# Attention scores of two token tiles made in one row of products, and both masked in VectorE's even step

### What does this kernel compute?

```python
scores = scale * np.matmul(q, k.transpose(0, 1, 3, 2))
mask_local = (rel >= 0) & (rel < stride)
mask_strided = (rel >= 0) & (pos[None, :] % stride == pos[:, None] % stride)
scores = np.where(masks[None, :, :, :], scores, -1000000000.0)
attn = np.exp(scores - np.max(scores, axis=-1, keepdims=True))
attn = attn / (np.sum(attn, axis=-1, keepdims=True) + 1e-09)
x = np.matmul(attn, v)              # then to (batch, seq, 512)
...
u = x + (x.transpose(0, 2, 1) @ U @ V).transpose(0, 2, 1)
x = u + np.maximum(u @ w_ch1, 0.0) @ w_ch2
...
mixed = np.real(np.fft.fft(np.fft.fft(x, axis=1), axis=2))
u = x + mixed                       # un: u normalised over the channels
out = u + np.maximum(un @ w_ch1_second, 0.0) @ w_ch2_second
```

### Which lines change?

Scores are made for two tiles in the even steps of g and for none in the odd ones. Each tile of the pair has its own half of the two banks. The wait for the masks stands ahead of the first tile of the pair only. VectorE masks both tiles one behind the other in the even step, once both tiles' scores are there. The pairs run across the borders of batches (11 tiles a batch).

```diff
--- before.py
+++ after.py
@@ -749,11 +749,11 @@
 
                 g, r, k = NQ * b + n, rows_of(n), keys_of(n)
                 kind = 2 if n >= NL else int(n > 0)
-                dve.wait_ge(s_scores, g + 1)
+                dve.wait_ge(s_scores, g + 2 - g % 2)
                 if g >= 4:
                     dve.wait_ge(s_pt, g - 3)
                 for i in range(HG):
-                    c = k * (i % 2)
+                    c = 2 * P * (g % 2) + k * (i % 2)
                     ins = nc.vector.tensor_tensor_reduce(
                         out=probs[0:r, g % 4, k * i:k * i + k], in0=pair_bank[0:r, i // 2, c:c + k],
                         in1=masks_sb[0:r, kind, 0:k], scale=-SCALE, scalar=3.0e38, op0=ALU.add, op1=ALU.min,
@@ -804,8 +804,10 @@
                     take_parts(b - 1, n // 5)
                 if prev and n in (1, 6):
                     mix_split(b - 1, n // 6)
-                if cur:
+                g = NQ * b + n
+                if cur and g % 2 == 0:
                     mask_scores(n, b)
+                    mask_scores((g + 1) % NQ, (g + 1) // NQ)
                 if prev and 1 <= n < 5:
                     add_u(b - 1, n - 1)
                 if prev and 6 <= n < 10:
@@ -1075,8 +1077,8 @@
 
             def scores(n, b):
                 g, r, k, h = NQ * b + n, rows_of(n), keys_of(n), int(n >= NL)
-                dst = pair_bank
-                if g:
+                dst, half = pair_bank, 2 * P * (g % 2)
+                if g and g % 2 == 0:
                     pe.wait_ge(s_masked, g)
                 if g == 0:
                     pe.wait_ge(s_first, 32)
@@ -1086,7 +1088,7 @@
                 for slot in range(2):
                     for a in range(2):
                         rows = slice(DH * a, DH * a + DH)
-                        ins = mm(dst[0:r, a, k * slot:k * slot + k], q_sb[h][b % 2][rows, slot, q0:q0 + r],
+                        ins = mm(dst[0:r, a, half + k * slot:half + k * slot + k], q_sb[h][b % 2][rows, slot, q0:q0 + r],
                                  k_sb[h][b % 2][rows, slot, k0:k0 + k], start=True, stop=True)
                 ins.then_inc(s_scores, 1)
 
@@ -1164,8 +1166,10 @@
                         return (n - lag, b) if cur else None
                     return (n - lag + NQ, b - 1) if prev else None
 
-                if cur:
+                g = NQ * b + n
+                if cur and g % 2 == 0:
                     scores(n, b)
+                    scores((g + 1) % NQ, (g + 1) // NQ)
                 if prev and 2 <= n < 5:
                     spread(b - 1, n - 1)
                 if prev and 7 <= n < 10:
```

### What did one profiled run look like?

How to read it: one execution, slowest core, us unless ns; L and a number is a source line. 1 busy time by engine, 2 the same in 40 slices (tenths; PEclk the granted TensorE clock), 3 DMA queues, 4 the chain that set the end, 5 groups by cost and what they waited for, 6 DMA issues and landing times. The chain is left out here.

```text
span 974.2 us, 14829 instructions
## 1 busy us (share of the span) xinstructions
PE 966.0 (99%) x5593; PEld 860.5 (88%) x5593; DVE 515.0 (53%) x1508; ACT 297.0 (30%) x706; POOL 75.1 (8%) x102
## 2 busy tenths in 40 slices
PE   9999999999999999999999999999999999999998
PEld 6787798999999999999998899899999999999997
DVE  5888788766679433636648737635214512222221
ACT  6888641111123222123224423223113311111111
POOL 0011000000000000303313204221000000000000
PEclk9999999999999999999999999999999999999999
DMA  9960032202315430431707605413234402211200
GB/s 260 293 164 12 1 109 81 82 1 81 125 37 189 154 98 1 146 98 49 238 19 251 203 1 169 153 35 114 76 131 162 161 2 98 98 51 47 98 33 33
DMA packets 67225, 101.17 MB, mean 104 GB/s; under 512 B 27185, under 2 KB 34833, under 8 KB 67154
## 3 DMA queue, kind: packets, MB, share of 16 engines
q1 hardware_dynamic: 63666, 90.46, 28.7%
q0 software_dynamic: 3200, 9.45, 3.3%
q10 hardware_dynamic: 288, 0.31, 0.1%
HBM read 67.17 MB, written 33.03 MB: 103 GB/s over the span
## 5 line engine op out<-in xcount | busy, mean ns | idle before, releaser
L824 DVE SCALAR_TENSOR_TENSOR hl<-pair_bank,hh 128x384 fp32r<-128x384 f32 x192 | 106.8, 556 | 384.0 <-ACT hh L578 383.5
L578 ACT ACTIVATE hh<-pair_bank 128x384 fp32r<-128x384 f32 x192 | 94.3, 491 | 572.2 <-PE pair_bank L1218 572.2
L1216 PE MATMUL pair_bank<-uh,w1h 128*128 128x384 f32 x768 | 260.9, 340 | 0.5 <-DVE ul L819 0.3
L1218 PE MATMUL pair_bank<-uh,w1l 128*128 128x384 f32 x768 | 258.9, 337 | 0.0
L1217 PE MATMUL pair_bank<-ul,w1h 128*128 128x384 f32 x768 | 258.0, 336 | 0.0
L1240 PE MATMUL bank<-w2h,hl 128*128 128x512 f32 x576 | 227.6, 395 | 0.0
L1239 PE MATMUL bank<-w2l,hh 128*128 128x512 f32 x576 | 227.0, 394 | 0.0
L1238 PE MATMUL bank<-w2h,hh 128*128 128x512 f32 x576 | 225.5, 391 | 0.6 <-DVE hl L824 0.5
L1216 PEld LDWEIGHTS pair_bank<-uh,w1h 128*128 128x128 f32 x768 | 144.4, 188 | 9.6 <-DVE ul L819 1.5
L1217 PEld LDWEIGHTS pair_bank<-ul,w1h 128*128 128x128 f32 x768 | 144.3, 188 | 6.9
L1218 PEld LDWEIGHTS pair_bank<-uh,w1l 128*128 128x128 f32 x768 | 144.0, 188 | 0.0
(11 more groups left out here) (110 smaller groups left out, 773.5 us busy)
## 6 DMA issues: line engine op xcount, KB each, us to landing
wraw<-w SPq DMA_DIRECT2D x64, 256.0 KB, 3.5
half<-res SPq DMA_DIRECT2D x36, 256.0 KB, 2.1
res<-half SPq DMA_DIRECT2D x12, 768.0 KB, 6.0
u_in<-un_t SPq DMA_DIRECT2D x12, 768.0 KB, 4.6
u_t<-acts SPq DMA_DIRECT2D x4, 1152.0 KB, 5.3
u_in<-u_t SPq DMA_DIRECT2D x6, 768.0 KB, 5.1
mixed<-res SPq DMA_DIRECT2D x18, 256.0 KB, 2.1
x<-mixed POOLq DMA_DIRECT2D x24, 192.0 KB, 5.6
```

The source lines that it names most:

```text
L578: nc.scalar.activation(hh[:, s % 2, :], hid_bank[s % 2][:, 0:GT], ACT.Relu).then_inc(s_hh, 1)
L824: nc.vector.scalar_tensor_tensor(hl[:, s % 2, :], hid_bank[s % 2][:, 0:GT], 0.0, hh[:, s % 2, :].bitcast(f32), ALU.max, ALU.subtract).then ...
L1216: mm(dst, w1h[:, f, c, :], uh[i][:, c, :], start=(c == 0), stop=False)
L1218: ins = mm(dst, w1l[:, f, c, :], uh[i][:, c, :], start=False, stop=(c == CT - 1))
```

### How long did it take before?

| what | value |
|---|---|
| median of 3 runs | 976.48 us |
| the profiled execution: own time, span | 975.98 us, 974.2 us |
| TensorE (PE) busy | 966.0 us, 99% of the span |
| TensorE weight loads (PEld) | 860.5 us, 88% |
| VectorE (DVE) | 515.0 us, 53% |
| ScalarE (ACT) | 297.0 us, 30% |
| granted TensorE clock, mean | 1.00 |

### Faster or slower?

Run time went up by 1.2%.

With the change the kernel took 987.72 us (median of 4 runs, 986.74 to 990.72), against 976.47 us before (four runs): ratio 1.0117, 95% interval 1.0105 to 1.0129, 11.3 us slower. The forecast was 986.5 us in a range of 978.5 to 995. Two of the four runs had a granted clock of 1.00 and took 986.74 and 987.16 us, some 10.5 us more than before; the other two had a mean clock of 0.998 and 0.994 and took 988.29 and 990.72.

A forecast was written before the change was run, and what follows sets the result against it. The prediction took attention to be bound by a pair's loop through VectorE's masks and norm, 5.35 us against 4.9. Twenty-two pairs losing 0.45 each add 10 us: 976.5 + 10 = 986.5 us, range 978.5 to 995.

The forecast's parts named there:

- After attention TensorE is busy without a break: After about 108 us: TensorE never pauses, so what attention gains or loses should reach the end whole.
- The wait for masks ahead of the scores: TensorE's wait for masks before every score product: the change removes it, but it costs only 2.6 us in all.
- The weighted product waits for the norm: Attention, one o_bank: weighted(m) waits for norm(m-1); in odd steps norm(g-3) now stands behind the pair's eight masks.
- TensorE does its other work: Attention: TensorE has only probs_turned twice, weighted and x_turned once, a spread or two, then should stop at weighted(g-2).
- the sum: Attention, terms of a pair's loop added up: 5.2 us with add_u, 4.8 us without.
- The loop of a pair: Attention, first score product to the next pair's: estimated 5.35 us on average against 4.9 before.
- The score term: Start of a pair's loop: two tiles' scores, 2 x 0.68 us, and about 0.1 to the first mask.
- The listed terms: A pair's loop: scores, eight masks 2 x 0.84, add_u 0.37, sums to weighted product 0.94, then about 0.75 us.
- the step from there to 5.35: Attention: strided tiles a little longer and a projection in an odd step raise the pair's average to 5.35 us.
- The other side: Attention: TensorE's other work covers masks and norm, waits are saved, about 973 us; chance 0.08 of over 0.2% faster.

### Why was the prediction right?

The change cost 11.3 us (976.5 to 987.7, ratio 1.0117), because it puts two results of VectorE behind eight masks instead of four, while the scores, masks and sums of a pair follow each other in one loop. The two are norm, the normalised values of a tile, which free the one bank of the weighted product, and add_u, which frees the one bank of the spread, the last product of the projection. From 8 us to the dense layers TensorE was idle for 12.6 us, against 0.5 before. The two runs that kept a clock of 1.00 were some 10.5 us slower than before; the median also holds runs with a little lower clock. The forecast was 986.5 us by nearly that mechanism; it named the norm and not add_u. What shows it: with the masks alone put back to one tile a step the kernel took 978.8 us; with a second bank for the weighted values, so that no product waits for the norm of the tile just ahead, 979.4 us; with that and add_u placed between the two tiles' masks, 974.9 us. With add_u placed there and one bank kept it took 1000.7 us: the norm came later still, and TensorE's granted clock fell to half for a part of attention. In all of these TensorE still made the scores in pairs, and three of them lost little or nothing, so the pairing itself is not the cause.

Point by point:

- *After attention TensorE is busy without a break, so a loss arrives whole.* Right in effect. From the first dense product to the end both kernels take 862.5 us, some 5.6 of them idle. That product moved from 111.7 to 122.8 us, and the span from 974.2 to 985.3, both by 11.1.
- *The wait for masks ahead of the scores is worth only 2.6 us.* Right as an upper bound; 0.7 us of it is left. The 2.6 us were waits of the weight loads, and TensorE's products still ran over most of them: it was idle for only 0.5 us from 8 us to the dense layers.
- *The weighted product waits for the norm, which now stands behind all eight masks.* Right. In the timeline of the changed kernel a norm ends at 71.00 us and the weighted product's loads start at 71.12. The bank that takes this wait away gave back 8.3 us. Of these, 1.6 us are not the change's, for the same bank took the kernel before from 976.65 to 975.03 us.
- *TensorE does its other work, a spread or two included, and then stops at the weighted product.* This step missed a wait. The odd step's spread needs add_u of the even step (both use the single h_bank), and add_u too went behind the eight masks. TensorE stops there first: its loads waited 7.9 us in all, against 0.8 before. In the loop with one bank this moves a stop rather than adding one, as the norm comes later than add_u; so the sum, which followed the norm, held. With the norm's wait removed, it is what remains: placing add_u earlier as well took off a further 4.5 us.
- *The loop of a pair: 5.2 us with add_u, 4.8 without, 5.35 on average with strided tiles and projections.* The 18 pairs from the first all-strided one on took (115.42 - 18.51) / 18 = 5.38 us each by the starts of their scores; the same tiles before took (104.43 - 17.26) / 18 = 4.84, where 4.9 was used. In one pair, from 66.85 to 72.73 us, the terms were: scores to first mask 1.23 (1.46 forecast), eight masks 1.68 (1.68), add_u 0.43 (0.37), sums to weighted product 0.93 (0.94), from there to the next scores 1.61 with a projection in it (0.75 without one). The score term was sized too high, since 16 score instructions in a row take 1.12 us and not 2 x 0.68; against that, the part from the weighted product to the next scores took 0.86 us more, most of it the projection, which stood in no term. The listed terms, with add_u in two thirds of the pairs, come to 5.07 us; the step from there to 5.35, for strided tiles and projections, was an estimate without its own working. It came out right, and 0.28 of the 0.45 us a pair hang on it. The measured loss of a pair is 5.38 - 4.84 = 0.54 us, so 9.7 of the 11.1 us lie in these 18 pairs and the rest nearly all ahead of them.
- *The other side, that TensorE's other work covers masks and norm and the time falls to 973 us.* It did not happen in the changed kernel. It nearly did with both waits taken away, at 974.9 us, but the kernel before with the second bank reached 975.0 us without any pairing, so the gain was the bank's.

The changed kernel lets VectorE start on the first tile only when the second one's products are done, since both tiles share two banks. The Trainium skill, "PSUM — Partial Sum Buffer", section "PSUM bank collisions raise a hardware error", wants the engines' accesses guarded by bank and group of partitions, or simply by bank, and not by address. No run here shows what happens otherwise; that wait for the second tile is part of the 1.23 us above.

What stays open: with the masks put back to one tile a step, the kernel was still 2.4 us slower than before. In its trace the loads idle 5.3 us at the weighted product (2.0 before) and 3.1 us at the spread (0.8 before), but no run took them apart. Nor did any run place add_u earlier in the kernel before, so how much of its 4.5 us would be had without the change is open.

### What carries over to other kernels?

Putting two tiles' work side by side on one engine also moves everything that stood between them in that engine's queue. Before joining two steps, list what the other engines await from that queue, and for each bank that exists only once ask how much work its producer has until the reader is through. When two results are late for the same reason, an edit that moves one of them alone may gain little or even harm (here 1000.7 us with one result moved, 974.9 with both freed); test them together as well as apart, and run the same edit on the kernel before, or its own gain is credited to the wrong cause.

### What did the runs show of the hardware?

A stop of TensorE that is longer by less than a microsecond can be followed by a loss far larger than itself. With two tiles masked in one step, one bank for the weighted values and add_u between the two tiles' masks, TensorE was busy for 0.74 of the 2 us from 38 to 40 (1.32 in the changed kernel), and the granted clock fell from 1.00 to 0.50, 1.2 GHz. It stayed there until about 57 us, although TensorE was busy for 2.00 of every 2 us from 42 on. The clock fell again around 91 and 108 us, each time behind a thin stretch of that kind (0.79 of the 2 us from 88 to 90, 0.78 from 106 to 108), and 12.2 of the 15.9 us that this kernel's trace (1003.2 us, the slowest of its four runs) lost in attention against the changed kernel lie in the pairs made at that clock. Not every thin stretch had this effect: from 32 to 34 us both kernels were busy for only 0.96 of 2 us and kept 1.00.

Up to 35 us the pairs of both kernels start at the same times within 0.2 us. The profiled run of the changed kernel kept a clock of 1.00, but two of its other runs had a mean of 0.998 and 0.994 and took 988.29 and 990.72 us, so a part of its loss in these runs may be the clock's. The Trainium skill, "TensorE: Matmul & The Clock Gate", section "What's actually happening", says that the throttled state is the default and that activity releases it. The trace agrees: the clock fell behind a thin stretch, from 38 to 40 us, and came back at about 57 us behind a busy one.
